# Attention with a second set of turned and masked tiles, and a reordered passage into the dense layer

**Profile.** The page is one execution under the profiler, slowest core; times in us unless marked ns, Lnnn a source line. Parts: engine busy times, 40 slices in busy tenths (PEclk is TensorE's granted clock), DMA queues, the critical chain, the costliest instruction groups (busy, mean ns, idle before and its releaser), DMA issues.

```text
span 753.0 us, 21855 instructions
## 1 busy us (share of the span) xinstructions
PE 696.6 (93%) x7980; PEld 512.9 (68%) x7981; DVE 504.1 (67%) x941; ACT 315.2 (42%) x547; POOL 161.4 (21%) x208
## 2 busy tenths in 40 slices
PE   6988897848799999999999999889999999999998
PEld 5665665737487677766777677577757776777665
DVE  8789888898777857576685778577476733333332
ACT  3666677861442513433341544523543542221221
POOL 2468676402211011201111110332122000000000
PEclk9799997859989999999999999999999999999999
DMA  9943200735856565637465564554232100000001
GB/s 211 243 99 102 44 29 30 253 127 156 213 153 195 173 203 160 202 92 254 113 179 183 170 192 146 190 173 96 57 84 67 32 15 2 29 28 28 23 20 43
DMA packets 105905, 90.48 MB, mean 120 GB/s; under 512 B 79616, under 2 KB 79616, under 8 KB 105856
## 3 DMA queue, kind: packets, MB, share of 16 engines
q1 hardware_dynamic: 57776, 59.51, 25.6%
q10 hardware_dynamic: 43888, 16.67, 9.7%
q0 software_dynamic: 4192, 13.64, 6.3%
HBM read 65.16 MB, written 15.47 MB: 107 GB/s over the span
## 4 chain that ended last, share of the span: by engine, by line
PE 60%; DVE 17%; issue 7%; ACT 6%; SPq 3%; DMA 2%; ACTq 2%; POOL 2%; DVEq 2%; POOLq 0%
PE SO_ps L876 5%; PE SO_ps L877 5%; PE SO_ps L878 5%; PE S_ps L876 4%; PE S_ps L878 4%; PE O_ps L893 4%; PE S_ps L877 4%; PE O_ps L892 4%; PE O_ps L891 4%; PE PT_ps L891 4%; PE PT_ps L893 4%; PE PT_ps L892 4%; DVE w_abs L1435 3%; SPq L447 2%; ACT w_ring L1062 2%
## 5 line engine op out<-in xcount | busy, mean ns | idle before, releaser
L876 PE MATMUL SO_ps<-xT,w_ring 128*128 128x128 f16 x832 | 143.2, 221 | 9.8 <-issue 4.8
L876 PE MATMUL S_ps<-xT,w_ring 128*128 128x128 f16 x832 | 140.8, 219 | 4.6 <-ACT xT L1162 1.3
L877 PE MATMUL SO_ps<-xT,w_ring 128*128 128x128 f16 x832 | 143.1, 221 | 0.0
L878 PE MATMUL SO_ps<-xT,w_ring 128*128 128x128 f16 x832 | 143.1, 221 | 0.0
L878 PE MATMUL S_ps<-xT,w_ring 128*128 128x128 f16 x832 | 140.8, 219 | 0.0
L877 PE MATMUL S_ps<-xT,w_ring 128*128 128x128 f16 x832 | 140.8, 219 | 0.0
L1062 ACT ACTIVATE w_ring<-stages,w_scale 128x1024 f32 (+1 forms) x80 | 85.7, 1137 | 82.3 <-DVE w_scale L1455 47.7
L1470 DVE SCALAR_TENSOR_TENSOR w_ring<-stages,w_scale,w_ring 128x1024 f32 (+1 forms) x80 | 97.7, 1280 | 26.3 <-ACT w_ring L1062 23.0
L876 PEld LDWEIGHTS SO_ps<-xT,w_ring 128*128 128x128 f16 x832 | 82.3, 99 | 15.6 <-issue 11.7
L876 PEld LDWEIGHTS S_ps<-xT,w_ring 128*128 128x128 f16 x832 | 81.4, 98 | 8.9 <-issue 5.4
L877 PEld LDWEIGHTS SO_ps<-xT,w_ring 128*128 128x128 f16 x832 | 82.3, 99 | 1.6
(11 more groups left out here) (343 smaller groups left out, 1217.3 us busy)
## 6 DMA issues: line engine op xcount, KB each, us to landing
stages<-in_moe_w SPq DMA_DIRECT2D x14, 2048.0 KB, 9.1
y_sorted<-y_sb ACTq DMA_DIRECT2D x28, 256.0 KB
stages<-in_moe_w SPq DMA_DIRECT2D x8, 512.0 KB, 3.5
stages<-in_moe_w_in SPq DMA_DIRECT2D x2, 2048.0 KB, 8.1
stages<-in_moe_w_out SPq DMA_DIRECT2D x2, 2048.0 KB, 9.1
x2T<-in_q SPq DMA_DIRECT2D x16, 192.0 KB, 3.3
x2T<-in_k SPq DMA_DIRECT2D x16, 192.0 KB, 3.8
stages<-in_v SPq DMA_DIRECT2D x16, 192.0 KB, 3.8
```

Source lines behind the costliest of these rows:

```text
L876: pe.matmul(h, w_hi_c, xT[parity][:, c, :], start=(c == 0), stop=False)
L877: pe.matmul(h, w_hi_c, xT[parity][:, DC + c, :], start=False, stop=False)
L878: last = pe.matmul(h, w1_v2[:, ring, 1, c, f * P:(f + 1) * P], xT[parity][:, c, :], start=False, stop=(c == DC - 1))
```

**Old kernel.**

| | before |
|---|---|
| median of 3 runs | 755.94 us |
| the profiled execution, its time / its span | 754.76 / 753.0 us |
| PE, busy | 696.6 us (93%) |
| DVE (VectorE), busy | 504.1 us (67%) |
| ACT (ScalarE), busy | 315.2 us (42%) |
| POOL (GpSimd), busy | 161.4 us (21%) |
| granted clock of PE, whole span | 0.964 |
| granted clock of PE, 25 to 43 / 104 to 120 / 120 to 139 us | 0.91 / 0.88 / 0.74 |
| DVE busy, 25 to 139 us (six stretches added) | 100.1 us |
| chain that ended last, by engine | PE 60%; DVE 17%; issue 7%; ACT 6% |

**Reference program.**

```python
# attention: batch 2, 8 heads, 768 positions, head_dim 64
scores = scale * np.matmul(q, k.transpose(0, 1, 3, 2))
keep = is_sink | in_window            # pos < 4, or 0 <= rel < 128
a = softmax(np.where(keep, scores, -1e9))
x = (a @ v)                           # as [1536 tokens, 512]
# experts: w1 [8, 512, 1024], w2 [8, 1024, 512]
noisy = x @ w_gate + log1p(exp(x @ w_noise)) * noise
for e in range(8):                    # the two best experts of a token
    out[mask] += top2_w[mask, k, None] * (np.maximum(x[mask] @ w1[e], 0) @ w2[e])
# dense: w_in [512, 2048], w_out [2048, 512]
h = out @ w_in
y = (h * (1.0 / (1.0 + np.exp(-h)))) @ w_out
```

**Change tried.** In attention, `PT_h`, `own_h`, `prev_h` and `sink_h` exist twice and are taken by the parity of the group. To make room, the second masked tiles lie in `y_pair`, and the second turned tile in the bank `SO_ps[:, 1]`; the place of the small sink products goes by parity too. PE turns the probabilities of group k + 1 before it attends group k, ScalarE takes the exponentials of k + 1 before it copies the sinks of k, and VectorE masks k + 1 where it masked k.

```diff
-        PT_h = PT_ps[:]...
+        PT_h = [... for a in (SO_ps[:, 1, :], PT_ps[:].rearrange("p a b -> p (a b)"))]
+        own_h = masked_pair(y_pair[0][:, 1, :], own_p)
+        prev_h = masked_pair(y_pair[1][:, 1, :], prev_p)
...
             def turn_probs(n):
                 gp = n % 2
                 pe.wait_ge(probs_lo, n + 1)
+                if 2 <= n < ALL - GROUPS + 2:
+                    pe.wait_ge(sinks_merged, n - 1)
                 for part in range(2):
                     for ht in range(4):
-                        pe.transpose(PT_h[:, 4 * part + ht, :], p_hl[gp][:, part, ht, :], identh[:])
+                        pe.transpose(PT_h[gp][:, 4 * part + ht, :], p_hl[gp][:, part, ht, :], identh[:])
+                if n:
+                    pe.wait_ge(sinks_copied, n)
...
-                attend(k)
                 if k + 1 < ALL:
                     turn_probs(k + 1)
+                attend(k)
...
             for k in range(ALL):                      # ScalarE
-                copy_sinks(k)
                 if k + 1 < ALL:
                     exps(k + 1)
+                copy_sinks(k)
...
+            mask_turned(0)                            # VectorE
             for k in range(ALL):
                 if k:
                     normalise(k - 1)
-                mask_turned(k)
+                if k + 1 < ALL:
+                    mask_turned(k + 1)
                 if k + 2 < ALL:
                     merge(k + 2)
```

```diff
-        WARM, KEEP_WARM, WARM_FIRST, WARM_SECOND = 24, 64, 20, 14
+        WARM, KEEP_WARM, WARM_FIRST, WARM_SECOND = 24, 12, 20, 14
...
             with engine.Fori(0, SLOTS // 2) as m:
-                body(2 * m + 1, 1)
-                body(2 * m + 2, 0)
+                phase = entry(engine, T_PHASE, 2 * m + 1)
+                with engine.If(phase >= 1):
+                    body(2 * m + 1, 1, phase)
+                    body(2 * m + 2, 0, entry(engine, T_PHASE, 2 * m + 2))
...
                         gather_y(1)                   # GpSimd
                         reduce_x(0)
+                        reduce_weights(1, E)
                         reduce_x(1)
...
-                        with pool.If(code >= 4):
-                            reduce_weights(1, E)
...
+            def down_first(between):                  # PE, in place of down_tile(0, 0, 0, ...)
+                w_out = w2_v2[:, E % 2]
+                pe.wait_ge(y2_ready, 1)
+                for f in range(FC):
+                    if f in between:
+                        between[f]()
+                    if f % 4 == 0:
+                        pe.wait_ge(h2_lo_ready, 3 + f // 4)
+                    if f % 2 == 0:
+                        pe.wait_ge(w_hi[1], PARTS * E + f // 2 + 1)
+                    pe.matmul(Y_ps[0], h_hi[:, 0, f, :], w_out[:, 0, f, :], start=(f == 0), stop=False)
+                    pe.matmul(Y_ps[0], h_lo[:, 0, f, :], w_out[:, 0, f, :], start=False, stop=False)
+                for f in range(FC):
+                    if f % 2 == 0:
+                        pe.wait_ge(out_lo, f // 2 + 1)
+                    last = pe.matmul(Y_ps[0], h_hi[:, 0, f, :], w_out[:, 1, f, :], start=False, stop=(f == FC - 1))
+                last.then_inc(y2_done, 1)
...
             def first_tiles():                        # VectorE
-                scale_weights(1, E)
-                split_lo(1, E, E % 2, [0])
-                unscale_half(0)
                 combine(0, 0)
                 measure_x2(0)
-                split_lo(1, E, E % 2, [1])
+                scale_weights(1, E)
+                dve.wait_ge(w_scaled[1], E + 1)
+                unscale_half(0)
                 dve.wait_ge(wy_ready, 1)
                 scale_x2(0)
...
                 lo_x2(1, 1)
+                split_lo(1, E, E % 2, [0])
+                take_turned(1, 1)
+
+            def first_hidden():                       # after measure_y of the last slot
+                split_lo(1, E, E % 2, [1])
+                act_parts(0, 0, 0, True)
+                split_lo(1, E, E % 2, [2])
+                act_lo(0, 0, 0)
+                split_lo(1, E, E % 2, [3])
```

More of the change, by code:

```diff
@@ L137, in build @@
         prev_p = sb("prev_p", [P, 4, P], F32)
-        own_h, prev_h = (a[:].rearrange("p a b -> p (a b)").bitcast(F16).rearrange("p (n b) -> p n b", n=8)
-                         for a in (own_p, prev_p))
-        sink_h = sb("sink_h", [8 * SINKS, P], F16)
+        sink_h = sb("sink_h", [8 * SINKS, 2, P], F16)
+        warm_rows = sb("warm_rows", [P, E], F32)
         sums = sb("sums", [P, 4], F32)
@@ L247, in build, with masked_pair @@
         x2 = sb("x2", [P, DM], F32)
+        def masked_pair(even, odd):
+            return [a.bitcast(F16).rearrange("p (n b) -> p n b", n=8) for a in (even, odd[:].rearrange("p a b -> p (a b)"))]
+        own_h = masked_pair(y_pair[0][:, 1, :], own_p)
+        prev_h = masked_pair(y_pair[1][:, 1, :], prev_p)
         x_split = [x2_split[:], rows[0], rows[1], *(a[:].rearrange("p c t -> p (c t)") for a in xT), x2[:].bitcast(F16),
@@ L264, in build, with SINK_ps @@
         O_ps_bank = pb("O_ps", [P, 512], F32)
-        PT_h = PT_ps[:].rearrange("p a b -> p (a b)").bitcast(F16).rearrange("p (n b) -> p n b", n=8)
+        PT_h = [a.bitcast(F16).rearrange("p (n b) -> p n b", n=8)
+                for a in (SO_ps[:, 1, :], PT_ps[:].rearrange("p a b -> p (a b)"))]
         O_ps = O_ps_bank[:, P:P + 4 * (D + 1)]
         TOP_ps, POW_ps = O_ps_bank[0:2, 0:P], O_ps_bank[:, 400:402]
-        SINK_ps = [bank[:, 404:404 + 2 * SINKS].rearrange("p (ii s) -> p ii s", ii=2) for bank in (O_ps_bank[:], SO_ps[:, 1])]
+        def SINK_ps(n):
+            banks = (O_ps_bank[:], SO_ps[:, 1] if n % 2 == 0 else PT_ps[:].rearrange("p a b -> p (a b)"))
+            return [bank[:, 404:404 + 2 * SINKS].rearrange("p (ii s) -> p ii s", ii=2) for bank in banks]
         FIRST_SINK_ps = [bank[:, 404:404 + NI * SINKS].rearrange("p (i s) -> p i s", i=NI) for bank in (O_ps_bank[:], SO_ps[:, 1])]
@@ L295, in build @@
         probs_ready, probs_turned, masked = sem("probs_ready"), sem("probs_turned"), sem("masked")
-        attended, x_ready = sem("attended"), sem("x_ready")
+        attended, x_ready, sinks_merged = sem("attended"), sem("x_ready"), sem("sinks_merged")
         dve_step, norm_step = sem("dve_step"), sem("norm_step")
@@ L331, in build @@
         sig_ready, act_ready = sem("sig_ready"), sem("act_ready")
-        out_ready, out_stored = sem("out_ready"), sem("out_stored")
+        out_ready, out_stored, out_lo = sem("out_ready"), sem("out_stored"), sem("out_lo")
         V_ABS, G_ABS = 0, 1
@@ L361, in slots @@
             with engine.Fori(0, SLOTS // 2) as m:
-                body(2 * m + 1, 1)
-                body(2 * m + 2, 0)
-            body(SLOTS, 1)
+                phase = entry(engine, T_PHASE, 2 * m + 1)
+                with engine.If(phase >= 1):
+                    body(2 * m + 1, 1, phase)
+                    body(2 * m + 2, 0, entry(engine, T_PHASE, 2 * m + 2))
+            body(SLOTS, 1, entry(engine, T_PHASE, SLOTS))
         def tiles(engine, body):
@@ L569, in _ @@
                     split_lo_x(t)
-            pool.indirect_dma_start(y_pair[0][:, 1, 0:E], None, noise,
+            pool.indirect_dma_start(warm_rows[:], None, noise,
                                     bass.IndirectOffsetOnAxis(ap=part_i[:, 0:1].bitcast(U32), axis=0)).then_inc(warmed, 16)
@@ L620, in gather_early, with slot @@
                         gather_y(2)
-            def slot(s, parity):
-                phase = entry(pool, T_PHASE, s)
+            def slot(s, parity, phase):
                 with pool.If(phase == 1):
@@ L644, in slot @@
                             reduce_weights(1, e + 1)
-                        with pool.If(code >= 4):
-                            reduce_weights(1, E)
-            slot(0, 0)
+            slot(0, 0, entry(pool, T_PHASE, 0))
             slots(pool, slot)
@@ L752, in attend @@
                 if n + GROUPS < ALL:
-                    sink_products(SINK_ps, (n + GROUPS) // GROUPS, [2 * g, 2 * g + 1])
+                    sink_products(SINK_ps(n), (n + GROUPS) // GROUPS, [2 * g, 2 * g + 1])
                 for k, rows_of in enumerate((8 * SINKS, 4 * SINKS)):
-                    pe.matmul(O_ps, sink_h[0:rows_of, :],
+                    pe.matmul(O_ps, sink_h[0:rows_of, n % 2, :],
                               v_sink_hl[0:rows_of, p, k].rearrange("p a b -> p (a b)"), start=(k == 0),
@@ L768, in attend @@
                             if i:
-                                pe.matmul(o, prev_h[:, 4 * a + ht, :], v_of(b, i - 1, t), start=False, stop=False,
+                                pe.matmul(o, prev_h[n % 2][:, 4 * a + ht, :], v_of(b, i - 1, t), start=False, stop=False,
                                           skip_group_check=True)
-                            last = pe.matmul(o, own_h[:, 4 * a + ht, :], v_of(b, i, t), start=False,
```

(77 more changed lines are left out.)

**Outcome.** The kernel now needs 7.6% more time.

The changed kernel takes 811.69 us (median of 4 runs, 810.17 to 812.91); the ratio to the kernel before is 1.0758, with a 95% interval of 1.0708 to 1.0808. The kernel before took 754.76 us in the median of the 13 runs that were made beside the experiments.

What follows compares the result with a forecast made beforehand. It took a loop of waits, no full engine, to set attention's pace, lengthened by masking k+1 before merging k+2. Sum: 756 + 48 + 5 - 3 = 806 us, 788 to 822 in eight cases of ten.

Steps and rivals of the forecast that it cites:

- The ring of 7.1 us a group: Attention: merge(k+2) followed at once by its own mask closes a longer loop, 7.1 us for each group.
- the chain from exponentials to transposes (4.24 us): Attention: exponentials to transposes' start 3.52 us, transposes 0.62, sinks' transpose with hand-over about 0.1, so 4.24 us.
- the two masks and the merge (2.66 us): Attention, VectorE: the part of the longer loop after the transposes, 2.66 us.
- hand-overs: Attention: further hand-overs in the longer loop, about 0.2 us more.
- 48 us: Attention: 21 turns make 149 us and the last chain 4.3, 156 us against 108.3, so 48 us more.
- 5 us for a lower clock: PE: it stands idle longer and may get a lower clock, 5 us added.
- the direction from a row: PE in attention: a possible lower clock, hinted by its 0.74 near the end of attention.
- a loop over the copy of the sinks and the next exponentials, 4.51 us: Attention before: exps(k+1) behind copy_sinks(k), which waits for turned probabilities; one turn takes 4.51 us; the change cuts it.
- The passage, 3 us of gain: Passage to the dense layer: gathers and second tile's copy freed from waits, reduction and tile 2's split against; 3 us gained.
- the split of the third tile (tile 2) behind all low splits: Passage: tile 2's split comes after all low splits, one reason to count only 3 us of gain.
- this was out of the second tile's way: Passage: second tile's copy no longer waits for VectorE to walk through empty slots, where it idled 3.28 us.

Runs made afterwards that it cites:

- the passage alone: Kernel before with only the passage to the dense layer changed (gathers first, w_out scaled later, low splits spread, 12 warming matmuls): 757.59 us, ratio 1.0041.

**Why the prediction was right.**

**Main cause.** The kernel is slower because VectorE, which works in order, masks group k + 1 and only then merges group k + 2. The maximum of a group comes right ahead of that group's own mask, and between the two lie the exponentials, two steps for their high part, GpSimd's subtraction and PE's transposes, 4.3 us in which VectorE cannot merge the next group. With only those two steps swapped back, all else left as changed, the kernel took 762.45 us instead of 811.69, while the kernel before took 754.76: 49.2 of the 56.9 us lie in this order.

**The ring of 7.1 us a group: right.** The prediction added the chain from exponentials to transposes (4.24 us), the two masks and the merge (2.66 us) and hand-overs, all from one group of the trace before. The trace after shows 7.04 us where the turn ran at PE's high level (8 transposes in 0.62 us). The mean over 21 groups is 7.32 us, against 5.04 us before.

**48 us, and 5 us for a lower clock: right, 53 us forecast for attention and 52.7 measured** (2.35 us later start and 50.35 us more until the last turn). The granted clock fell as expected, with the same work of PE spread over a longer time: 0.65 in place of 0.90 in the groups. Eight transposes of 128 columns took 0.62 us at the high level and 1.03 us at the low one, and the groups with the longer turns are 7.5 us long instead of 7.05; there are 12 such in 21, which makes about 5.4 us. The prediction named the direction from a row but derived the 5 us from none, so that this term hits is partly luck. The lower clock is a consequence, not the cause: with the mask and the merge swapped back it rose to 0.89 with no other step taken.

**What the old pace was: right for some groups.** The prediction took a loop over the copy of the sinks and the next exponentials, 4.51 us, as what set the pace before; that held for 10 of 21 groups, and the mean was 5.04 us. The loop was indeed cut, but the forecast did not say what would take its place had the merge stayed early. The kernel with the two steps swapped back shows it in one stretch: a ring over two groups of 9.11 us, 4.56 a group, with VectorE's own iteration as a part of it. Over all groups it took 5.10 us each, so second buffers and the deeper order won no pace here.

**The passage, 3 us of gain: mis-sized, measured as about none.** With the passage alone changed the ratio to the kernel before was 1.0041 (1.0006 to 1.0076). The gains were real: in the trace the first gather came 6.3 us and the second tile's copy 7.4 us earlier. The prediction named what stands against them, the split of the third tile (tile 2) behind all low splits, but charged too little: it made PE wait 4.67 us, where before PE had not waited for that tile. In front of that split stand also 2.54 us in which VectorE walks through the rest of the slots; the prediction had counted only that this was out of the second tile's way. A further part was not in the sum: PE's granted clock between the last expert slots and the first dense tiles was 0.91 and 0.83 in two stretches of 20 us, where it had been 1.00 in both; with the passage alone it was 1.00 and 0.94. Whether the 12 warming matmuls in place of 64 have a part in that was not tested. Where the first `down` ends (the products of tile 0 with `w_out`), the lead is gone: 43.95 us after the third last copy of y out of the experts, 43.47 before, and 43.47 with the passage alone.

**Missing from the sum: 3.9 us behind the last group.** Between the last turn of probabilities and the last copy of turned x lie 12.02 us instead of 8.16. PE now turns the last group first and then attends the one before it, so matmuls that used to lie ahead of the last turn lie behind it (2.0 us in the changed kernel, 1.2 us before), and the turns of x that follow run at the lower clock (24 in 2.57 us instead of 1.36). The kernel with mask and merge swapped back has the same order on PE, with those 24 turns at the high level, and took 10.67 us here; with the passage alone it was 8.51. So some 2.5 us go with the deeper order; that the remaining 1.4 are the clock is read from the traces and not tested.

**Why 806 us was forecast and 811.7 measured.** Between the two traces lie 57.4 us, and the terms of the sum give 50. The rest is 3.9 us behind the last group, 2.0 us in the passage and the dense layer (1.0 us gained, 3 forecast) and 1.8 us in the experts, which no run explains, less 0.3 us in attention. The first three go the same way.

With mask and merge swapped back, the kernel was still 1.03% (0.49 to 1.58) slower than before. Its trace puts this into attention: 3.0 us up to the last turn and 2.5 us behind it, and nothing in what follows. That this is the price of the deeper order with its new waits is the plain reading, but each trace is one execution, and no run has the deeper order without the passage.

**What to carry to other kernels.**

When a pipeline over several in-order engines is made deeper, write down for each engine how many iterations lie between an item's last step there and its next one; moving a consumer one iteration ahead without moving its producer takes a whole iteration of slack away, and the ring through the other engines can then set the pace. The ring can be summed from one group of the trace before: 7.1 us forecast, 7.04 measured with PE at its high level, 7.32 in the mean. The Trainium skill, Perfetto Trace Analysis, Identifying Performance Opportunities, says that a gap that repeats on the engine that should be saturated can mean too little room for the next tile, with the count of buffers as one reason. Here the trace shows another reason: buffers were doubled, and the gap on VectorE ahead of the mask grew from 0.15 to 3.44 us, since an order of work and not a buffer stood behind it.

When an engine's long splits are put off to fill its gaps, look at what stands behind them in its list: the 7.4 us won at the second tile were down to 2.2 us at the third, and to nothing at the end of the first `down`. Compare two kernels at a mark ahead of which both have done the same work.

**What the runs showed of the hardware.**

PE's two clock levels are seen in the warming matmuls of 256 columns. Before, 64 of them took 7.16 us, 0.112 each; in the changed kernel 12 of them took 2.64 us, 0.22 each (timeline of PE, after):

```profile
539.96 2.64 PE L1002 MATMUL S_ps<-ones 128*128 128x256 f16 x12 [2.00 <-issue]
```

The second is the level of 1.2 GHz, the first that of 2.4 GHz. With the passage alone changed the same 12 took 1.49 us, so at the high level 52 more of them took 7.16 - 1.49 = 5.67 us, 0.109 each from start to start. The Trainium skill, TensorE: Matmul & The Clock Gate, Wait — 56ns, not 53.3ns?, gives the time from start to start as the columns divided by the clock, with about 2.5 ns more at the high level alone. For 256 columns that makes 109 and 213 ns, an estimate by that page. The trace agrees with the first (0.109 us); the 0.22 of the low level has the length of the last matmul in it and is in keeping with the second.

I had not expected that the dozen would run at the low level. They took 1.49 us at the high level with the passage alone and with the swap, and 2.64 us at the low one in the changed kernel, with nearly the same work ahead of them and similar idle times just before them (2.09, 1.58 and 2.00 us). What decided the level is not shown.
